# Attention's middle 27 token steps as a loop on TensorE, and the early q copies on GpSimd

### What does this kernel compute?

```python
def _attn_ref(q, k, v, g_norm):                      # (8, 8, 576, 64) each, g_norm (64,)
    kv = np.einsum('bhsd,bhse->bhde', k, v)
    out = np.einsum('bhsd,bhde->bhse', q, kv)
    rms = np.sqrt(np.mean(out * out, axis=-1, keepdims=True) + 1e-06)
    return (out / rms * g_norm).astype(np.float32)

def _moe_ref(x, modality_id, w_gate, modality_bias, w1, w2):   # x (4608, 512), 8 experts
    logits = x @ w_gate + modality_bias[modality_id]
    e_idx = np.argmax(logits, axis=1)
    ...
        h = np.maximum(x[mask] @ w1[e], 0.0)
        out[mask] = gate_w[mask, None] * (h @ w2[e])
    return out

def _moe2_ref(x, w_gate, w_val, w_out):                        # d_ff 1536
    return ((1 / (1 + np.exp(-(x @ w_gate)))) * (x @ w_val)) @ w_out
```

### What does the change do?

TensorE's slots 6 to 32 become a loop of three turns with nine slots each on that engine alone (`pe.Fori`); nine slots are two batches, so that every buffer number is the same in each turn, and the counts that the waits look for are computed from the turn's number. The logits and ranks of the first two groups, which fall into the loop, stand in conditional blocks (`pe.If`). The slots before and after stay in straight line. The buffers of a step go by its place in the turn (`o % J % 2`) where they went by `o % 2`, so that two steps in a row share a buffer at a turn's border. GpSimd copies the q columns of steps 0 to 29, in two copies each; ScalarE copies those of the last six. GpSimd makes the hot rows of the first group in between, from step 20 on.

```diff
     EARLY = UNITS
+    HAND = 30
+    HOT_AT = 20
...
-            return ps[:, 4 + 2 * (o % 2):6 + 2 * (o % 2), :].rearrange("p b (h c) -> p (b h) c", h=2)[:, :, 0:2 * KX].rearrange("p h (j c) -> p h j c", j=2)
+            slot = o % J % 2
+            return ps[:, 4 + 2 * slot:6 + 2 * slot, :].rearrange("p b (h c) -> p (b h) c", h=2)[:, :, 0:2 * KX].rearrange("p h (j c) -> p h j c", j=2)
...
-            pool.wait_ge(pair_made, 1)
-            for g, (c0, m) in enumerate(GROUPS):
-                pool.wait_ge(spot_made, g + 1)
-                for k in range(c0 // 2, OWN[g] if g in OWN else (c0 + m) // 2):
+            def spread(s):
+
+                wait(pool, pe_qt, s if s % J == 0 else s - 1)
+                for b in sorted({2 * s // J, (2 * s + 1) // J}):
+                    if 2 * s <= J * b or s == 0:
+                        pool.wait_ge(q_in[b % 2], 16 * (b // 2 + 1))
+                made = qp[:, s % J % 2].rearrange("p j (h d) -> p j h d", h=PAIRS)
+                for n in range(2):
+                    b, j = (2 * s + n) // J, (2 * s + n) % J
+                    last = nc.gpsimd.tensor_copy(made[:, n], qt[:, b % 2, :, DH * j:DH * j + DH])
+                last.then_inc(qp_made, 1)
+
+            def hot_rows(g, pairs):
+
+                for k in pairs:
                     for part in range(2):
                         last = hot_row(nc.gpsimd, k, part)
-                last.then_inc(hot_made, 1)
+                return last
+
+            FIRST = GROUPS[0][1] // 2
+            ahead_of = [FIRST * n // (HAND - HOT_AT) for n in range(HAND - HOT_AT + 1)]
+            for s in range(HAND):
+                spread(s)
+                if s >= HOT_AT:
+                    if s == HOT_AT:
+                        pool.wait_ge(pair_made, 1)
+                        pool.wait_ge(spot_made, 1)
+                    last = hot_rows(0, range(ahead_of[s - HOT_AT], ahead_of[s - HOT_AT + 1]))
+            last.then_inc(hot_made, 1)
+            for g, (c0, m) in enumerate(GROUPS):
+                if g > 0:
+                    pool.wait_ge(spot_made, g + 1)
+                    last = hot_rows(g, range(c0 // 2, OWN[g] if g in OWN else (c0 + m) // 2))
+                    last.then_inc(hot_made, 1)
...
-                if s < S:
-                    wait(act, pe_qt, s - 1)
+                if HAND <= s < S:
+                    if s == HAND:
+                        act.wait_ge(qp_made, HAND)
+                    act.wait_ge(pe_qt, s if s % J == 0 else s - 1)
                     for b in sorted({2 * s // J, (2 * s + 1) // J}):
-                        if 2 * s <= J * b or s == 0:
+                        if 2 * s <= J * b or s == HAND:
                             act.wait_ge(q_in[b % 2], 16 * (b // 2 + 1))
-                    made = qp[:, s % 2].rearrange("p j (h d) -> p j h d", h=PAIRS)
+                    made = qp[:, s % J % 2].rearrange("p j (h d) -> p j h d", h=PAIRS)
...
+            def settled(p):
+
+                if not isinstance(p, int):
+                    pe.sem_inc(pe_turn, 1)
+
+            def kv_products(p, b, hp1):
+
                 if hp1 == 0:
-                    wait(pe, m_kept, b)
-                    pe.wait_ge(k_in[b % 2], 16 * (b // 2 + 1))
-                    pe.wait_ge(v_in[b % 2], 16 * (b // 2 + 1))
+                    wait(pe, m_kept, 2 * p + b)
+                    pe.wait_ge(k_in[b % 2], 16 * (p + b // 2 + 1))
+                    pe.wait_ge(v_in[b % 2], 16 * (p + b // 2 + 1))
+                    settled(p)
...
+            def first_of(p, c):
+
+                b = BEGIN.index(c) if c in BEGIN else BATCH
+                return b if not isinstance(p, int) or 2 * p + b < BATCH else BATCH
+
+            def attend(p, c):
+
+                if c >= LAG_OUT:
+                    u = c - LAG_OUT
+                    o = J * p + u
+                    pe.wait_ge(m_kept, 2 * p + (2 * u + 1) // J + 1)
+                    wait(pe, x_normed, 2 * o if u % J == 0 else 2 * (o - 1))
                     pe.wait_ge(qt_kept, o + 1)
+                    settled(p)
...
                                     rows = slice(DH * hp0, DH * hp0 + DH)
-                                    last = mm(ps[R * n:R * n + R, 4 + 2 * (o % 2) + hp0, 256 * hp1 + KX * jj:256 * hp1 + KX * jj + KX],
-                                              qT[rows, o % 3, 2 * jj + hp1, R * n:R * n + R], kvx[rows, b % 2, hp1, n, :], start=True, stop=True)
+                                    last = mm(ps[R * n:R * n + R, 4 + 2 * (u % J % 2) + hp0, 256 * hp1 + KX * jj:256 * hp1 + KX * jj + KX],
+                                              qT[rows, u % 3, 2 * jj + hp1, R * n:R * n + R], kvx[rows, b % 2, hp1, n, :], start=True, stop=True)
...
+                u = c - LAG_T
+                o = J * p + u
+                if u >= 0 and (not isinstance(p, int) or o < S):
+                    if u == 0 and isinstance(p, int) and p == 0:
                         pe.wait_ge(const_made, 1)
                     pe.wait_ge(qp_made, o + 1)
                     wait(pe, qt_kept, o)
...
+            TURNS = (T // (2 * J)) - 1
+            BEFORE = LAG_OUT + LAG_OUT
+            for hp1 in range(2):
+                kv_products(0, 0, hp1)
+            for c in range(BEFORE):
+                attend(0, c)
+            with pe.Fori(0, TURNS) as p:
+                for c in range(BEFORE, BEFORE + J):
+                    attend(p, c)
+                    for g in range(LAST - 1):
+                        for lag, stage in ((LAG_LG, logits), (LAG_RANK, ranks)):
+                            if (ENDS[g] + lag - BEFORE) % J == c - BEFORE:
+                                with pe.If(p == (ENDS[g] + lag - BEFORE) // J):
+                                    stage(g)
+            for s in range(BEFORE + J * TURNS, SLOTS):
+                o = s - LAG_OUT
+                if o < S:
+                    attend(TURNS, s - J * TURNS)
                 if s == SOON_AT:
-                    pe.wait_ge(off_made, CLOSE + 1)
-                    pe.wait_ge(hot_soon_made, 1)
-                    pe.wait_ge(hot_made, CLOSE + 1)
-                    pe.wait_ge(last_hot_made, 1)
-                    pe.wait_ge(acc_made, CLOSE + 1)
-                    for k in range(SOON_K):
-                        for part in range(2):
-                            last = mm(ps[:, 3, SOON_LIST], hot[:, k, part], hot_soon[:, k], start=(k == 0 and part == 0), stop=(k == SOON_K - 1 and part == 1))
-                    last.then_inc(pe_soon, 1)
+                    soon_products()
                 if s - LAG_LG in ENDS:
                     g = ENDS.index(s - LAG_LG)
-                    m = GROUPS[g][1]
-                    if s > SOON_AT:
-                        pe.wait_ge(soon_made, 2)
-                    pe.wait_ge(lgh_made, ENDS[g] + 1)
-                    wait(pe, off_made, g)
-                    for hp in range(PAIRS):
-                        last = mm(ps[:, 3, logit_cols(g)], fold[:], lgh[:, g % 2, hp, 0:m].rearrange("p j e -> p (j e)"), start=(hp == 0), stop=(hp == PAIRS - 1))
-                    last.then_inc(pe_lg, 1)
+                    logits(g)
                     if g == LAST:
...
```

More of the change, by code:

```diff
@@ L368, in moe_program @@
         to_made, seat_in = sem("to_made"), sem("seat_in")
-        turn = sem("turn")
+        turn, pe_turn = sem("turn"), sem("pe_turn")
         gate_in = [sem(f"gate_in{n}") for n in range(2)]
@@ L1511, in _ @@
             mm = nc.tensor.matmul
-            def kv_products(b, hp1):
+            def settled(p):
+                if not isinstance(p, int):
+                    pe.sem_inc(pe_turn, 1)
+            def kv_products(p, b, hp1):
                 if hp1 == 0:
-                    wait(pe, m_kept, b)
-                    pe.wait_ge(k_in[b % 2], 16 * (b // 2 + 1))
-                    pe.wait_ge(v_in[b % 2], 16 * (b // 2 + 1))
+                    wait(pe, m_kept, 2 * p + b)
+                    pe.wait_ge(k_in[b % 2], 16 * (p + b // 2 + 1))
+                    pe.wait_ge(v_in[b % 2], 16 * (p + b // 2 + 1))
+                    settled(p)
                 for j in range(J):
@@ L1558, in down @@
                 last.then_inc(pe_y, 1)
[L1560 to L1566, removed]
+            def first_of(p, c):
[7 more added lines that the diff above has]
+                    wait(pe, x_normed, 2 * o if u % J == 0 else 2 * (o - 1))
                     pe.wait_ge(qt_kept, o + 1)
+                    settled(p)
                     for jj in range(2):
-                        b = (2 * o + jj) // J
+                        b = (2 * u + jj) // J
                         for hp1 in range(2):
@@ L1573, in _ @@
                                     rows = slice(DH * hp0, DH * hp0 + DH)
-                                    last = mm(ps[R * n:R * n + R, 4 + 2 * (o % 2) + hp0, 256 * hp1 + KX * jj:256 * hp1 + KX * jj + KX],
```

(65 more changed lines are left out.)

### What did one profiled run look like?

How to read it: one execution, slowest core, us unless ns; L and a number is a source line. 1 busy time by engine, 2 the same in 40 slices (tenths; PEclk the granted TensorE clock), 3 DMA queues, 4 the chain that set the end, 5 groups by cost and what they waited for, 6 DMA issues and landing times.

```text
span 1464.1 us, 25176 instructions
## 1 busy us (share of the span) xinstructions
PE 1377.7 (94%) x8290; PEld 1133.1 (77%) x8291; DVE 905.3 (62%) x1525; ACT 444.3 (30%) x768; POOL 297.8 (20%) x354
## 2 busy tenths in 40 slices
PE   4677789999999999999999999999999999999997
PEld 4566678878888888777788888888888888888886
DVE  3667876777577775466765556555665556655551
ACT  3665222223222223244422124222232222321231
POOL 0054445444444443222010001100001000010011
PEclk9978799999999999999999999999999999999999
DMA  9993366767567766389975441744408444044420
GB/s 347 335 331 121 105 175 192 230 193 216 160 182 212 206 178 173 122 273 337 340 192 184 148 149 49 210 178 151 154 27 234 153 150 165 14 180 151 151 80 29
DMA packets 132434, 262.69 MB, mean 179 GB/s; under 512 B 20200, under 2 KB 85736, under 8 KB 126208
## 3 DMA queue, kind: packets, MB, share of 16 engines
q1 hardware_dynamic: 72928, 200.20, 41.0%
q10 hardware_dynamic: 48224, 31.71, 8.4%
q0 software_dynamic: 11200, 29.69, 6.2%
HBM read 179.44 MB, written 51.73 MB: 158 GB/s over the span
## 4 chain that ended last, share of the span: by engine, by line
PE 76%; DVE 7%; issue 6%; DMA 5%; ACT 2%; DVEq 2%; ACTq 1%; SPq 0%; another core or an unknown queue 0%; POOL 0%; POOLq 0%
PE ps L1715 31%; PE ps L1695 17%; PE ps L1557 10%; PE ps L1543 10%; PE ps L1685 2%; PE ps L1574 1%; PE ps L1523 1%; DMA mixes<-mix 1%; DMA vt<-in_v 1%; PE ps L1599 1%; DVE ew L1042 1%; DVEq L1307 1%; DMA wraw<-in_moe_w_out 1%; PE ps L1727 1%; DVE ht L1223 1%
## 5 line engine op out<-in xcount | busy, mean ns | idle before, releaser
L1715 PE MATMUL ps<-a_hi,st 128*128 128x512 f32 x1344 | 421.5, 389 | 0.7 <-DVE u L1460 0.5
L1715 PEld LDWEIGHTS ps<-a_hi,st 128*128 128x128 f32 x1344 | 252.4, 188 | 53.9 <-DVE a_lo L1418 0.9
L1695 PE MATMUL ps<-wo,shi 128*128 128x512 f32 x816 | 255.6, 395 | 6.4 <-DVE slo L1427 5.6
L1715 PE MATMUL ps<-a_lo,st 128*128 128x512 f32 x672 | 261.4, 389 | 0.0
L1543 PE MATMUL ps<-ew,xhi 128*128 (+1 forms) x640 | 202.8, 399 | 5.0 <-DVE xlo L1148 5.0
L1557 PE MATMUL ps<-ew,hhi 128*128 (+1 forms) x640 | 200.8, 396 | 5.4 <-DVE hlo L1230 5.3
L1695 PEld LDWEIGHTS ps<-wo,shi 128*128 128x128 f32 x816 | 154.3, 190 | 43.1 <-DVE slo L1427 5.4
L740 POOL DMA_INDIRECT out<-ot,out_tok x36 | 35.9, 998 | 722.1 <-ACT ot L910 716.9
L1695 PE MATMUL ps<-wo,slo 128*128 128x512 f32 x408 | 161.5, 396 | 0.0
L1543 PEld LDWEIGHTS ps<-ew,xhi 128*128 128x128 f32 x640 | 122.9, 193 | 31.7 <-issue 6.3
L1557 PEld LDWEIGHTS ps<-ew,hhi 128*128 128x128 f32 x640 | 121.9, 191 | 32.5 <-issue 7.1
(11 more groups left out here) (242 smaller groups left out, 1829.8 us busy)
## 6 DMA issues: line engine op xcount, KB each, us to landing
st<-mixes SPq DMA_DIRECT2D x48, 1792.0 KB
raw<-in_moe_w SPq DMA_DIRECT2D x64, 512.0 KB
hq<-h ACTq DMA_DIRECT2D x160, 128.0 KB
mixes<-mix SPq DMA_DIRECT2D x24, 512.0 KB, 8.4
xg<-xs ACTq DMA_DIRECT2D x146, 64.0 KB
kt<-in_k SPq DMA_DIRECT2D x8, 1152.0 KB, 9.8
vt<-in_v SPq DMA_DIRECT2D x8, 1152.0 KB, 12.8
qt<-in_q SPq DMA_DIRECT2D x8, 1152.0 KB, 8.6
```

Of the source, the lines that this page charges most:

```text
L1695: last = mm(ps[:, 4 + m, :], s[:, rows], wo[f // 2][:, w, f % 2], start=(f == 0 and w == 0 and s is shi[slot]), stop=(f == GC - 1 and s is ...
L1715: last = mm(bank_of(f, idx), st[f % 2][:, at:at + 128], x[:, idx, k, :], start=(k == 0 and w == 0 and x is a_hi), stop=(k == 1 and w == 1))
```

### How long did it take before?

| what | before |
|---|---|
| timed runs, median (lowest to highest) | 1462.51 us (1460.22 to 1467.91) |
| span of the profiled execution | 1464.1 us, with no time of its own beside it |
| TensorE matmul busy (PE) | 1377.7 us, 94% of the span |
| VectorE, ScalarE, GpSimd busy | 905.3, 444.3, 297.8 us |
| PE busy in the first 8 of 40 slices, in tenths | 4 6 7 7 7 8 9 9 |
| GpSimd busy in the same slices | 0 0 5 4 4 4 5 4 |
| DMA busy in the same slices | 9 9 9 3 3 6 6 7 |

### What was expected?

The prediction took TensorE's late code in attention as the limit: 14.7 us off the path, 9 us kept, less about 1 us at each of three borders and loop control, leaving 5 to 6 us: 1457 us, range 1446 to 1470 us.

### What happened to the run time?

Slower: a run takes 0.71% more time than it did.

The changed kernel took 1474.24 us (median; 1471.31 to 1476.14), the kernel before 1462.81 us beside it (the mean of the middle two of its four runs; the table of the kernel before gives the lower of the two): a ratio of 1.0071 with a 95% interval of 1.0052 to 1.0089. It is slower by some 10 us. The profiled execution took 1474.82 us, with a span of 1473.0 us.

What follows compares the result with a forecast made beforehand.

Steps and rivals of the forecast that it cites:

- the price of a border: At the turns' borders in TensorE's loop: waiting for the last step's norm costs about 1 us each at three of them.
- what "issue" meant: TensorE, 20 to 160 us: most of 29.4 us idle is late code; the loop takes 14.7 us off, 9 us kept.
- The loop does spare the fetches: TensorE's second and third turns, 18 of 36 slots, should find their code there, if the whole body is kept.
- The first turn still paid: TensorE's loop, first of three turns of nine slots: it must still fetch its code; no size of its own.
- The cap by DMA: Loads during attention: DMA engines at 1.04 from 100 to 110 us, so last k and v can't come much earlier.
- the strongest way to the other side: Slots 20 to 29: GpSimd's 36 us sets the pace; with border waits and refetched body 1472 us; no chance of its own.
- GpSimd's copies were counted as nothing: Attention's q copies: GpSimd's price bounded at 47 us for 30 steps, mostly idle engine; nothing counted for ScalarE losing 30 copies.
- everything behind attention move with its end: Routing, VectorE's weight splits and expert tiles, a serial chain, should move up with attention; 5 to 6 us left.

### Why was the prediction wrong?

**The main cause.** In the change the buffers go by a step's place in a round of nine, so that the last step of a round and the first of the next share one output buffer in PSUM, and at steps 9, 18 and 27 TensorE must wait for the norm of the step right before, where it needed that of the step before that. This wait alone, put into the kernel before in straight line and with ScalarE's copies, took 1472.46 us beside 1462.9, a ratio of 1.0075 (1.0050 to 1.0101); the whole change has 1.0071 (1.0052 to 1.0089). Together with the shared q buffers it measured 1.0071 (1.0046 to 1.0096).

**The step that failed: the price of a border.** The prediction took about 1 us at each of three, from the length of a slot (3.6 us), without following the chain that the wait closes. With the wait alone the runs give 0.0075 x 1462.9 = 11 us for the three (9.6 us by the medians), 3.7 us each on average. With one buffer between them, TensorE, ScalarE's square, VectorE's sum, ScalarE's root and VectorE's scaling run one after the other instead of side by side: at the first border 4.56 us passed between the two outputs. In the changed kernel TensorE stood 3.79, 2.48 and 7.04 us at the three, all released by VectorE's `xb`, the normalised output; before, it stood 1.44, 0.20 and 0 us there, and 3.22 us at step 28, which after the change doesn't wait. That is 13.3 us against 4.9, and the last output matmuls came 8.0 us later. The longest falls where VectorE places a group of tokens ahead of that norm; from 120 to 130 us TensorE was busy 2.11 us and VectorE 9.01 us. How the cost divides is open: the third border by itself measured only 1.0011 (0.9993 to 1.0029), though it put off the later steps by 4.2 us and the first matmul of the expert tiles by 2.5 us in its trace.

**The step that failed with it: what "issue" meant.** The prediction read most of 29.4 us of idle time as late code and let the loop save half of it, 14.7 us, of which it kept 9. Of that idle time 17.4 us stood before output matmuls, and these wait for the norm: 13 of the 17 stops, 14.5 us, ended within 0.3 us behind an `xb`, and the other four, 2.9 us, lie within a run of equal matmuls. In straight-line code such waits can be filed under "issue": the one border that stopped TensorE for 7.38 us until 0.10 us behind VectorE's `xb` was named so; in the loop a wait of the same kind bears VectorE's name. Before, step 28 stood 3.22 us for "issue" and started at 125.46 us; the norm that it needed was written by 124.62 + 0.74 = 125.36 us. What can be taken for late code are the stops within a run of equal matmuls: 0.28, 1.33, 1.83, 0.83 and 0.43 us from 70 to 133 us, 4.7 us in all, in the stretch where the changed kernel runs its second turn and most of its third.

**What held.** The loop does spare the fetches: the queue taken for TensorE's code moved 10 packets from 70 to 133 us before and none after the change. Written out again, with borders and GpSimd's copies kept, the kernel had a ratio of 1.0101 (1.0064 to 1.0139) where the looped one has 1.0071, so the loop would be worth some 0.3%; the intervals overlap, and that gain isn't proven by the times. In the traces the first matmul of the expert tiles starts at 164.4 us with the loop and at 171.5 us with its turns written out. The first turn still paid: at 67.55 us TensorE had stopped for 3.71 us within a run of equal matmuls. The Trainium skill ("Runtime: NRT & Kernel Launch", "Instruction fetch mechanics") gives TensorE 128 KiB of instruction memory, refilled in blocks of 16 KiB: the 10 packets with 0.16 MB agree with such blocks, and the second and third turn without fetches show that a body can stay there. It calls the cost of a block "mostly hidden"; here a stop taken for such a fetch held TensorE for 5.85 us, in the kernel with GpSimd's copies alone.

**What didn't come into play.** The cap by DMA: TensorE waited 2.4 us in all for a v load, and the DMA engines were idle from 120 to 130 us. Nor the strongest way to the other side, GpSimd as the pace: two copies took 0.82 us, where the prediction allowed for up to 1.58, and GpSimd stood 61.9 us waiting for TensorE. The 1472 us given for that case were near the measured time by luck: it named the border waits among its causes, but not as the main one, and no body was fetched anew.

**A smaller miss.** GpSimd's copies were counted as nothing. Alone, without loop and borders, they measured 1.0027 (1.0013 to 1.0040), 4 us. In that trace TensorE stopped for 5.85 us within a run of equal matmuls where it stopped for 1.83 us before, and with the copies, the borders and the turns written out it stopped there for 6.43 us. In the change the loop leaves no such stop, so what the copies cost there isn't shown.

The parts fit within wide intervals: borders +0.75% and GpSimd +0.27% make 1.02%, and the kernel with both and without the loop measured 1.01% (0.64 to 1.39). The loop's -0.30% is the difference between that and the change, not a measurement of its own.

**What follows attention.** The prediction let everything behind attention move with its end. In the traces it doesn't. The first matmul of the expert tiles came 8.0 us later with the change, 8.7 us with the wait for the norm alone, 7.3 us with GpSimd's copies alone and 2.5 us with the third border alone; the spans were 8.9, 4.9, 2.6 and 1.0 us longer. These are single executions, but a delay of attention's end is no measure of what the kernel loses.

### What carries over to other kernels?

When a loop makes buffer numbers static, look at what happens at the turn's border: an odd number of steps with two buffers makes neighbours share one, and the wait that follows empties the pipeline behind it. Price such a border by the whole chain from the write to the last reader, and by whatever that reader's engine does in between, not as a share of a slot. Before "issue" is read as late code, compare the end of the wait with the ends of the instructions that its semaphore counts; a stop within a run of equal instructions is the surer sign of late code.

### What did the runs show of the hardware?

A TensorE loop of nine slots, 661 matmuls with a weight load each in its second turn (69.4 to 103.5 us), ran that turn and, as far as 133 us, the third without a code fetch. In straight line the code from 70 to 105 us, 702 matmuls, came in 5 packets with 0.08 MB. With 288 more matmuls in the body (each slot holds its output matmuls twice, and a branch skips one copy), which by that count makes about 0.11 MB, an estimate, the code queue moved 14 packets from 70 to 133 us, with stops of up to 7.30 us, and the kernel took 1505.97 us. Whether the length or the branches did that wasn't taken apart.

GpSimd copied 256 elements of 4 bytes on each partition in 0.395 us (median), 1.5 ns an element. Its two-input subtract of 512 elements took 1.332 us in the kernel before (median; 1.579 us by the mean), 2.6 ns an element; VectorE's subtract of the same size into the same tile took 0.684 us (median). The Trainium skill ("GPSIMD Engine Reference", "4.1 Engine selection") says that two-input operations are about twice as slow there as on VectorE and one-input ones roughly at line rate. The factor of 1.95 between the two subtracts agrees with the first. No run here shows the second: ScalarE made a copy of the same size in 0.401 us in the changed kernel, but VectorE made none.
